# Mixture of experts on one core: token and gates travel with the scattered rows, and the two last blocks' rows are added into a zeroed array

## The edit

Each scattered row becomes four floats longer (516 instead of 512): a number that names the token, its position in `rows_dram`, and the token's two gates. The gates are for that computed by routing phase, on ScalarE and VectorE, and GpSimd writes the token number ahead of each tile's scatters. After the first expert's weights GpSimd computes from the tails of the two last blocks' rows one gate and one token number for each of their 256 rows. A third array in DRAM, `late_dram` (one row for each token and 128 spare ones, 3,328 KB), is zeroed behind the other two. Token rows whose result lies in one of the two last blocks are gathered from a zero row of `done_dram` instead; so all 24 gathers wait only for the store of the third block from the end. The last block but one is stored, read back, scaled by GpSimd and added by rows into `late_dram` with a scattering DMA that adds; the last block is scaled by ScalarE as it leaves PSUM and added in the same way, without a store of its own, behind the landing of the first. Then SyncE reads `late_dram` back in two halves (six tiles each) and VectorE adds it to the sums. ScalarE, no longer VectorE, scales the first of the gathered rows.

```diff
 
     CAP = TOK + P
     rr_dram = nc.dram_tensor("rr_dram", [S], F32, kind="Internal").ap()
-    rows_dram = nc.dram_tensor("rows_dram", [NE * CAP, DM], F32, kind="Internal").ap()
-    done_dram = nc.dram_tensor("done_dram", [NBLK * P, DM], F32, kind="Internal").ap()
+    rows_dram = nc.dram_tensor("rows_dram", [NE * CAP, DMX], F32, kind="Internal").ap()
+    done_dram = nc.dram_tensor("done_dram", [(NBLK + 1) * P, DM], F32, kind="Internal").ap()
+    late_dram = nc.dram_tensor("late_dram", [TOK + P, DM], F32, kind="Internal").ap()
+    late_d = late_dram[0:TOK].rearrange("(b p j) d -> b p j d", b=B, j=QT)
     done_blk = done_dram.rearrange("(b p) d -> b p d", p=P)
 
     with ExitStack() as ctx:
 
-        W_AT, X_AT, T_AT, C_AT = 0, 2 * 2 * SLOT * 4, 2 * 2 * SLOT * 4 + NT * DM * 4, 203 * 1024 + 256 + 128
-        ARENA = C_AT + 4 * 1024 + 320
+        W_AT, X_AT, T_AT, C_AT = 0, 2 * 2 * SLOT * 4, 2 * 2 * SLOT * 4 + NT * DMX * 4, 203 * 1024 + 576
+        ARENA = C_AT + 4 * 1024 + 288
         first = (nc.sbuf_base + 31) // 32 * 32
         ctx.enter_context(nc.sbuf_tensor("arena", [P, ARENA // 4], F32))
...
             load_out_weights(HALF0 - 1)
             sp.wait_ge(late_raw[HALF0 - 1], 16)
             sp.wait_ge(late_hi[HALF0 - 1], 16)
-            sp.dma_start(rows_dram.rearrange("(p b) (c d) -> p (b c) d", p=P, d=P),
-                         zero_row[:, None, :].broadcast_to([P, NE * CAP // P * KC, P])).then_inc(s_rows_zeroed, 16)
+            sp.dma_start(rows_dram.rearrange("(p b) w -> p (b w)", p=P).rearrange("p (c d) -> p c d", d=P + 1),
+                         zero_row[:, None, :].broadcast_to([P, NE * CAP // P * DMX // (P + 1), P + 1])).then_inc(s_rows_zeroed, 16)
             sp.dma_start(done_dram.rearrange("(p b) (c d) -> p (b c) d", p=P, d=P),
-                         zero_row[:, None, :].broadcast_to([P, NBLK * KC, P])).then_inc(s_done_zeroed, 16)
+                         zero_row[:, None, 0:P].broadcast_to([P, (NBLK + 1) * KC, P])).then_inc(s_done_zeroed, 16)
+            sp.dma_start(late_dram.rearrange("(p b) (c d) -> p (b c) d", p=P, d=P),
+                         zero_row[:, None, 0:P].broadcast_to([P, (TOK + P) // P * KC, P])).then_inc(s_late_zeroed, 16)
 
 
...
                 else:
                     if e == 2:
                         sp.wait_ge(s_routed, 1)
+                        sp.wait_ge(s_end_scattered, 16 * 2 * (NT - END))
+                        sp.wait_ge(s_mix_made, 1)
+                        last = last_block(sp)
+                        but_last = sp.value_load(tab_but[0:1, 0:1], min_val=NSURE - 2, max_val=NBLK - 2)
+                        for x, b in enumerate((but_last, last)):
+                            row = sp.value_load(tab_row[0:1, bass.ds(b, 1)], min_val=0, max_val=NE * CAP - P)
+                            sp.dma_start(late_meta[:, x, :], rows_dram[bass.ds(row, P), DM:DMX]).then_inc(s_late_meta, 16)
                     sp.wait_ge(s_w1_ready, e - 1)
                     h_end = sp.value_load(tab_hend[0:1, e - 2:e - 1], min_val=1, max_val=2 * NBLK + 1)
                     sp.wait_ge(s_bh_ready, h_end)
@@ -580,6 +614,11 @@
                 expert_raw(e, 3, at)
 
 
+            sp.wait_ge(s_stored, 16 * last)
+            sp.dma_start(late_y[:], done_blk[but_last]).then_inc(s_late_y, 16)
+            sp.wait_ge(s_late_added, 16 * 2)
+            for b in range(B):
+                sp.dma_start(y_late[:, b * QT:(b + 1) * QT, :], late_d[b]).then_inc(late_in[b], 16)
             for t in range(NT):
                 sp.wait_ge(s_mixed, t + 1)
...
                 pool.wait_ge(s_pos_made, phase_of(t) + 1)
                 if t == 0:
                     pool.wait_ge(s_rows_zeroed, 16)
+                pool.iota(X2[:, t, DM:DM + 1], pattern=[[0, 1]], base=TOK - t // QT * S - t % QT, channel_multiplier=-QT,
+                          allow_small_or_imprecise_dtypes=True).then_inc(s_meta_made, 1)
+                pool.wait_ge(s_meta_made, t + 1)
                 for c in range(2):
                     pool.indirect_dma_start(out=rows_dram, out_offset=bass.IndirectOffsetOnAxis(ap=pos[:, c, t:t + 1], axis=0),
...
                 scatter(t)
             for t in range(END, NT):
                 scatter(t)
+            def late_gates():
+
+                pool.wait_ge(s_late_meta, 32)
+                step = 0
+                for x in range(2):
+                    at, row, left = late_meta[:, x, 1:2], late_row[:, x:x + 1], late_meta[:, x, 0:1]
+                    t = [late_t[:, x, i:i + 1] for i in range(6)]
+                    pool.tensor_tensor(t[0], at, row, ALU.subtract).then_inc(s_late_calc, 1)
+                    pool.iota(t[3], pattern=[[0, 1]], base=0, channel_multiplier=1,
+                              allow_small_or_imprecise_dtypes=True).then_inc(s_late_calc, 1)
+                    pool.tensor_scalar(t[4], left, 0.0, None, ALU.is_equal).then_inc(s_late_calc, 1)
+                    pool.tensor_scalar(t[5], left, -1.0, float(TOK), ALU.mult, ALU.add).then_inc(s_late_calc, 1)
+                    pool.wait_ge(s_late_calc, step + 4)
+                    pool.tensor_scalar(t[1], t[0], 0.0, None, ALU.is_ge).then_inc(s_late_calc, 1)
+                    pool.tensor_scalar(t[2], t[0], float(P), None, ALU.is_lt).then_inc(s_late_calc, 1)
+                    pool.tensor_tensor(t[4], t[4], t[3], ALU.mult).then_inc(s_late_calc, 1)
+                    pool.wait_ge(s_late_calc, step + 7)
+                    pool.tensor_tensor(t[1], t[1], t[2], ALU.mult).then_inc(s_late_calc, 1)
+                    pool.tensor_tensor(t[0], t[5], t[4], ALU.add).then_inc(s_late_calc, 1)
+                    pool.wait_ge(s_late_calc, step + 9)
+                    pool.tensor_scalar(t[2], t[1], -1.0, 1.0, ALU.mult, ALU.add).then_inc(s_late_calc, 1)
+                    pool.wait_ge(s_late_calc, step + 10)
+                    pool.tensor_tensor(late_t[:, x, 1:3], late_t[:, x, 1:3], late_meta[:, x, 2:4], ALU.mult).then_inc(s_late_calc, 1)
+                    pool.wait_ge(s_late_calc, step + 11)
+                    pool.tensor_tensor(late_g[:, x:x + 1], t[1], t[2], ALU.add).then_inc(s_late_calc, 1)
+                    pool.tensor_scalar(late_id[:, x:x + 1], t[0], 0.0, None, ALU.add).then_inc(s_late_calc, 1)
+                    step += 13
+                pool.wait_ge(s_late_calc, step)
+
             for e in range(1, NE):
                 expert_weights(e)
+                if e == 1:
+                    late_gates()
+
+            def gather(t, k_):
+                to, signal = ((y_low[:, t, :], rows_in[t]), (y_high(t), rows_in[t]))[k_]
+                pool.indirect_dma_start(out=to, out_offset=None, in_=done_dram,
+                                        in_offset=bass.IndirectOffsetOnAxis(ap=pos_done[:, k_, t:t + 1], axis=0)
+                                        ).then_inc(signal, 16)
+
+            def add_block(x, rows):
+                pool.indirect_dma_start(out=late_dram, out_offset=bass.IndirectOffsetOnAxis(ap=late_id[:, x:x + 1], axis=0),
+                                        in_=rows, in_offset=None, compute_op=ALU.add).then_inc(s_late_added, 16)
 
             pool.wait_ge(s_done_pos, 1)
+            pool.wait_ge(s_mix_made, 1)
             pool.wait_ge(s_end_scattered, 16 * 2 * (NT - END))
             pool.wait_ge(s_done_zeroed, 16)
-
-            before_last = pool.value_load(tab_before[0:1, 0:1], min_val=1, max_val=NBLK)
-            pool.wait_ge(s_stored, 16 * before_last)
-            pool.tensor_tensor(spare[:, 0:1], minus1[:], half[:], ALU.add)
+            pool.wait_ge(s_late_zeroed, 16)
+            last = last_block(pool)
+            but_last = pool.value_load(tab_but[0:1, 0:1], min_val=NSURE - 2, max_val=NBLK - 2)
+            pool.wait_ge(s_stored, 16 * but_last)
+            pool.tensor_tensor(spare[:, 0:1], minus1, half, ALU.add)
             for t in range(NT):
-                pool.indirect_dma_start(out=y_low[:, t, :], out_offset=None, in_=done_dram,
-                                        in_offset=bass.IndirectOffsetOnAxis(ap=pos_done[:, 0, t:t + 1], axis=0)
-                                        ).then_inc(low_in[t], 16)
-
-            pool.wait_ge(s_w1_ready, NE)
-            pool.wait_ge(s_w2_ready, NE)
-            last = last_block(pool)
-            pool.wait_ge(s_stored, 16 * (last + 1))
-            pool.tensor_tensor(spare[:, 1:2], minus1[:], half[:], ALU.add)
-            for t in range(NT):
-                pool.indirect_dma_start(out=y_high[:, t, :], out_offset=None, in_=done_dram,
-                                        in_offset=bass.IndirectOffsetOnAxis(ap=pos_done[:, 1, t:t + 1], axis=0)
-                                        ).then_inc(high_in[t], 16)
+                gather(t, 0)
+                gather(t, 1)
+                if t == 6:
+                    pool.wait_ge(s_late_y, 16)
+                    pool.tensor_tensor(late_y[:], late_y[:], late_g[:, 0:1].broadcast_to([P, DM]), ALU.mult).then_inc(s_late_scaled, 1)
```

(147 more changed lines are left out.)

20 lines of the change are left out of this document (9 added, 11 removed).

## The program it belongs to

```python
x = attention(q, k, v, proj)            # bucketed attention, 1536 tokens x 512
h = x @ w_in                            # 512 x 2048
g = np.where(h >= 1, h, np.where(h <= -1, 0.0, (h + 1) ** 2 / 4))
x = g @ w_out
logits = x @ w_gate
noisy = logits + np.log1p(np.exp(x @ w_noise)) * noise
top2 = np.argpartition(-noisy, 2, axis=1)[:, :2]        # 2 of 8 experts for each token
top2_w = softmax(noisy at top2)                         # / (sum + 1e-9)
for e in range(8):
    for k in range(2):
        mask = top2[:, k] == e
        y = np.maximum(x[mask] @ w1[e], 0.0) @ w2[e]    # 512 -> 1024 -> 512
        out[mask] += top2_w[mask, k, None] * y
```

## Baseline

| | |
|---|---|
| time, median of 3 runs | 938.16 us (935.99 to 938.90) |
| the profiled execution: time, span | 937.73 us, 936.1 us |
| TensorE busy | 892.4 us, 95% of the span |
| VectorE, ScalarE, GpSimd busy | 372.5, 341.7, 353.5 us |
| granted TensorE clock, mean | 0.978 of full speed |
| chain that ended last | TensorE 89%, VectorE 3%, GpSimd 3%, issue 2% |
| DMA | 164.10 MB, mean 175 GB/s |
| zeroing of `rows_dram`, 26,624 KB | lands after 81.4 us |
| zeroing of `done_dram`, 7,936 KB | lands after 104.0 us |

### Its profile

How to read it: one execution, slowest core, us unless ns; L and a number is a source line. 1 busy time by engine, 2 the same in 40 slices (tenths; PEclk the granted TensorE clock), 3 DMA queues, 4 the chain that set the end, 5 groups by cost and what they waited for, 6 DMA issues and landing times.

```text
span 936.1 us, 13028 instructions
## 1 busy us (share of the span) xinstructions
PE 892.4 (95%) x4156; PEld 705.2 (75%) x4157; DVE 372.5 (40%) x655; ACT 341.7 (37%) x515; POOL 353.5 (38%) x260
## 2 busy tenths in 40 slices
PE   8999999999999999999999999999999999999960
PEld 6666777677667888888888877888888888888850
DVE  5566777777622223223322437322211222222234
ACT  3455555665443334434443342222222222222210
POOL 2113333310105742223422344530612656665555
PEclk9899999999999999999999999999999999999995
DMA  4236454522108799990100075842915799896558
GB/s 95 65 84 156 113 146 110 136 60 52 44 24 259 238 348 348 348 299 23 68 1 1 24 265 195 295 155 80 357 45 209 239 311 353 253 326 238 205 164 279
DMA packets 161169, 164.10 MB, mean 175 GB/s; under 512 B 47876, under 2 KB 117092, under 8 KB 161128
## 3 DMA queue, kind: packets, MB, share of 16 engines
q1 hardware_dynamic: 132856, 96.27, 33.8%
q0 software_dynamic: 19424, 52.43, 17.8%
q10 hardware_dynamic: 8848, 14.88, 4.7%
HBM read 108.35 MB, written 51.95 MB: 171 GB/s over the span
## 4 chain that ended last, share of the span: by engine, by line
PE 89%; DVE 3%; POOL 3%; issue 2%; ACT 1%; DMA 1%; POOLq 0%; ACTq 0%; DVEq 0%
PE ps_scores L1580 15%; PE ps_po L1604 15%; PE ps_po L1389 13%; PE ps_scores L1377 7%; PE ps_scores L1449 4%; PE ps_ab L1440 4%; PE ps_ab L1438 4%; PE ps_ab L1439 4%; PE ps_scores L1451 4%; PE ps_scores L1450 4%; PE ps_scores L1361 4%; PE ps_scores L1589 3%; PE ps_ab L1344 2%; PE ps_ab L1335 1%; POOL y_low L785 1%
## 5 line engine op out<-in xcount | busy, mean ns | idle before, releaser
L635 POOL TENSOR_TENSOR w_lo<-w_raw,w_hi 128x2048 fp32r<-128x2048 f32 (+1 forms) x44 | 166.7, 3789 | 153.6 <-DMA w_hi<-in_moe_w_dram 46.4
L1389 PE MATMUL ps_po<-probs,v_sums 128*128 128x258 f32 (+1 forms) x384 | 141.2, 491 | 1.6 <-ACT o_sums L845 1.6
L690 POOL TENSOR_TENSOR h_gate<-h_quad,h_over 128x512 f32<-128x512 f32 x48 | 61.7, 1286 | 155.3 <-ACT h_quad L874 155.0
L1036 DVE TENSOR_REDUCE row_max<-ps_scores 128x1 f32<-128x768 f32 x96 | 91.5, 956 | 66.5 <-PE ps_scores L1361 65.9
L1389 PEld LDWEIGHTS ps_po<-probs,v_sums 128*128 128x128 f32 x384 | 67.4, 191 | 60.1 <-issue 54.9
L1204 DVE TENSOR_SCALAR h_relu<-ps_scores 128x512 f32<-128x512 f32 x27 | 18.7, 691 | 224.9 <-PE ps_scores L1580 224.8
L833 ACT ACTIVATE probs<-ps_scores 128x768 f32<-128x768 f32 x96 | 77.7, 810 | 81.5 <-PE ps_scores L1377 81.5
L669 POOL TENSOR_TENSOR X_T<-o_sums,row_rinv 64x512 f32<-64x512 f32 (+1 forms) x32 | 34.2, 1087 | 149.6 <-DMA row_rinv<-rr_dram 149.5
L1604 PE MATMUL ps_po<-w_hi,h_T_hi 128*128 (+1 forms) x216 | 87.1, 403 | 0.0
L1580 PE MATMUL ps_scores<-w_hi,x_T_hi 128*128 (+1 forms) x216 | 84.9, 393 | 0.6 <-DVE x_T_lo L1199 0.6
L1580 PE MATMUL ps_scores<-w_hi,x_T_lo 128*128 (+1 forms) x216 | 84.7, 392 | 0.0
(11 more groups left out here) (214 smaller groups left out, 1527.8 us busy)
## 6 DMA issues: line engine op xcount, KB each, us to landing
w_raw<-in_moe_w_dram SPq DMA_DIRECT2D x32, 1024.0 KB, 7.4
w_hi<-in_moe_w_dram POOLq DMA_DIRECT2D x30, 1024.0 KB, 7.6
rows_dram<-zero_row SPq DMA_DIRECT2D x1, 26624.0 KB, 81.4
done_dram<-zero_row SPq DMA_DIRECT2D x1, 7936.0 KB, 104.0
x_rows<-rows_dram ACTq DMA_DIRECT2D x29, 256.0 KB, 5.4
done_dram<-y_rows ACTq DMA_DIRECT2D x27, 256.0 KB, 4.1
w_hi<-in_moe_w_in_dram POOLq DMA_DIRECT2D x8, 512.0 KB, 4.6
w_raw<-in_moe_w_in_dram SPq DMA_DIRECT2D x8, 512.0 KB, 3.9
```

Source lines behind the costliest of these rows:

```text
L635: return pool.tensor_tensor(w_lo[:, slot, bass.ds(at, n)], w_raw[:, slot, bass.ds(at, n)], w_hi[:, slot, bass.ds(at, n)].bitcast(F32), ALU ...
L1036: dve.reduce_max(mx[:, h % 2, t:t + 1], s_bank(s), AX_X).then_inc(s_max_made, 1)
L1389: ins = pe.matmul(ps_po[:, at:end], VS[:, n % 2, c, :], Pf[:, g % 3, at:end], start=(c == 0), stop=(c == QT - 1))
```

## A guess before measuring

TensorE was taken to bound the kernel until the last block, then a 31 us tail paced by GpSimd's 24 gathers. A span of about 937 to 938 plus 1.6 us gave 939.0 us, no change; range 932 to 946.

## On the chip

The kernel now needs 9.8% more time.

| | before | after |
|---|---|---|
| time, median | 937.21 us (4 runs) | 1027.92 us (1026.08 to 1030.03, 4 runs) |
| ratio, 95% interval | | 1.0976 (1.0959 to 1.0992) |
| profiled execution: time, span | 937.73, 936.1 us | 1026.08, 1024.4 us |
| start of the copy of the last block's result | 905.42 us | 990.73 us |
| from there to the end of the span | 30.7 us | 33.7 us |

What follows compares the result with a forecast made beforehand.

Steps and rivals of the forecast that it cites:

- about 1 us of VectorE's work: Ahead of the tail: about five more small operations per routing phase, 0.2 us each, cost some 1 us, partly hidden.
- The early start: Tail: gathers wait only for the store issued at 881.4 us, so begin near 884 instead of 896; 12 us gained.
- the price of the adding scatters: Tail: the first add's landing, then the second add, each priced like a gather at 4 to 5.3 us, reach 916.
- the case that they take 8 to 9 us: Tail: adding scatters, two in a row, land that slowly; about 946 us. Chance of any slower outcome 0.34.
- The first half of `late_dram`: Tail: read back after the second add near 916; at 7.4 us a megabyte, there near 924.
- VectorE's additions behind the first half: Tail: 12 additions and 4 sums at most 0.75 us each, 11 us by a bit less for the additions.
- the gathers be done 5.5 us earlier: Tail: the last gather issues near 923.5, so by the gathers alone the end would be about 932.
- an end at 937.5 us: Tail: first half there near 924, VectorE's 11 us behind it, and the store adding 2.6 us.

Runs made afterwards that it cites:

- pieces and placement mended: Kernel after the change, with rows_dram zeroed in 512 B pieces and the MLP and expert buffers and constants moved 64 B further on in SBUF; 942.86 us, ratio 1.0076.
- its three variants: Kernel before, rows_dram zeroed in pieces of 516 B, of 512 B shifted by 8 B, or of 576 B; 1014.3, 1040.6 and 936.7 us.

## Review

### Why the prediction was wrong

The forecast was 939.0 us, no change, with a range of 932 to 946 us; measured were 1027.9 us, 9.8% slower.

**The main cause was not in the forecast at all.** The token rows are scattered into an array in DRAM that has to be zeroed before. The change made its rows 516 floats long and, so that the count comes out even, zeroed it in pieces of 516 B instead of 512 B. Such pieces do not begin on 64-byte boundaries. The zeroing of 26.8 MB then landed 208.9 us after its issue instead of 81.4 us, GpSimd stood 82.2 us in front of its first scatter, and because it also makes a part of each MLP chunk, TensorE idled 75.0 us. With the pieces of 512 B put back in the changed kernel it took 949.7 us, 78.3 us less; with pieces of 516 B as the only edit to the kernel before, that one took 1014.3 us instead of 937.2. It is where the pieces lie, not their length: 512 B pieces shifted by 8 B gave 1040.6 us, 576 B pieces, each on a 64-byte boundary, 936.7 us. (Those three kernels ran once each; the kernel before varied by 3 us.) Pieces on multiples of 16 or 32 B were not tried, so how fine a boundary is still fast stays open.

**The step that failed** is the one that took everything ahead of the tail as about 1 us of VectorE's work. The forecast looked at what the engines do in the routing phases and did not name the zeroing, which was in the diff and in the table of times, so it put its change at nothing. That zeroing had landed near 396 us, and GpSimd first needed it at 438 us: a margin of 42 us on 81. The new one took 127.5 us longer, and of that 82.2 us became GpSimd's wait and 75.0 us TensorE's.

The Trainium skill, "DMA: Bandwidth & Descriptors", section "Specifications", gives 512 B as the least transfer for full rate and says that below it there is a read-modify-write. Pieces of 516 B pass that rule, and the runs show them at 136 GB/s against 348: here the measurement decides, the size alone is not enough.

Where a piece starts matters among multiples of 64 B too, if less: 348 GB/s for 512 B pieces on multiples of 256 B, 268 when they begin 128 B off one (both in the changed kernel with pieces and placement mended), and 300 for 576 B pieces on multiples of 64 B; per piece 1.47, 1.91 and 1.92 ns. The Trainium skill, "DMA: Bandwidth & Descriptors", section "How a descriptor splits into AXI transactions", says of reads that every transaction of a descriptor has to start on a multiple of 256 B, so that a descriptor which begins off one starts with a transaction from the multiple below. By that rule, as an estimate, the first of these pieces takes two transactions and the other two take three, and the runs, which write, agree. The pieces shifted by 8 B would take three as well and took 4.19 ns, so that rule does not explain the large loss. What the memory does with such a write no run here shows.

**A second miss: where buffers stand in SBUF.** The longer rows moved the buffers of TensorE's activation operands (not those of the weights) by 192 B, off a multiple of 128 B. That made each expert block 12.47 us instead of 12.39 and the MLP's 48 chunks 5.7 us longer in sum. Moving the buffers, and the constants with them, by 64 B more in the kernel with 512 B pieces gave 942.9 us instead of 949.7: 6.8 us, of which 0.5 us can be the difference between the two chips. The forecast had no term for it.

**The start of the experts** was priced at about 1 us of small operations on VectorE. Between the MLP's last chunk and the first block's result lie 38.6 us with pieces and placement mended instead of 35.4 before, so the term was 3.2 us. The part that the forecast had is there and was sized well: the five new operations of a routing phase take 0.8 us in VectorE's row, and TensorE waits for VectorE behind them. What it left out is the rest. TensorE waits 1.6 us longer for the scattered rows (2.9 against 1.3 us), and its granted clock then stands at 0.50 (1.2 GHz) for 6.8 us instead of 3.4, so that VectorE waits 0.7 us for a matmul which before had been there in time. The last scatter ahead of it lands 8.0 us after its issue instead of 6.2, with rows that mostly begin off the 64-byte boundary; that this is the reason is argued from the zeroing's runs, not shown by itself.

**The tail came out near its number, in part by luck.** The early start was right: the first gather was issued 9.0 us ahead of the copy of the last block's result before and 21.6 us ahead after, the 12 us of the forecast. So was the price of the adding scatters, 4 to 5.3 us each: they took 4.9 and 5.0, and the case that they take 8 to 9 us, said to be the strongest threat, did not come. The first half of `late_dram` was forecast 18.6 us behind the copy and was there after 18.2, but by two errors that cancel: the second add had landed 9.0 us behind the copy, not near 10.6, and the half is 1.5 MB, priced like a transfer of 1 MB at 7.4 us, and took 9.2. The whole tail was forecast at 32.1 us and took 33.7, against 30.7 before, but the path that ends last is another. The forecast had VectorE's additions behind the first half set the end, and the gathers be done 5.5 us earlier. In the trace the last gather is issued even earlier than forecast (14.9 us behind the copy, not 18.1), yet takes 11.6 us instead of about 5, and VectorE waits for it: the 3.1 MB that are read back and the last gathers are in the DMA engines together, and the forecast had no term for that. With most of that read left out, the gathers take 5 us, the tail takes 27.2 us, and the kernel 936.1 us against 935.9 for the kernel before. So even then the change only breaks even: what the tail gains, the start of the experts loses.

The sum itself was also loose: its terms (an end at 937.5 us, up to 1 us for VectorE, 1.6 us between span and time) give 939.1 to 940.1 us, and the forecast says 939.0. Beside a miss of 89 us this does not matter.

So of 90.7 us, 78.3 are the pieces of the zeroing, 6.8 the placement in SBUF, and the rest, 5.6 to 6.9 us depending on which chip's median of before is taken, is the tail (3.0 us) and the later start of the experts (3.2 us).

### What to carry to other kernels

When rows in DRAM grow by a few words, look at every transfer that touches the array, the one that clears it too, and ask on which boundary each contiguous piece now begins; here it was enough to zero the same bytes in pieces of 512 B and one rest, and that saved 78 us. Padding the rows to a multiple of 64 B would align the scattered rows as well; that was not tried. A transfer with no wait behind it in the profile has a margin, and the margin is a number to be written into the sum. When a buffer grows in SBUF, keep what lies behind it on the boundary that it had: moved by 192 B, the buffers cost 6.8 us with no wait anywhere to show it, only a longer distance between equal blocks. And a longer wait of TensorE can cost more than its length: look at the granted clock behind it.

### What the runs showed of the hardware

- Writes from SBUF to DRAM, zeroing with 128 partitions: 348 GB/s with pieces of 512 B that begin on multiples of 512 B, 300 GB/s with 576 B on multiples of 64 B, 306 GB/s with 512 B on multiples of 128 B (348 on multiples of 256 B and 268 between them; 291 in all where the row of zeros that is read lay 64 B off a multiple of 128 B in SBUF), 136 GB/s with 516 B on multiples of 4 B, 123 GB/s with 512 B on multiples of 8 B that are 8 B off the 64-byte boundary. The DMA engines show as fully busy in all of them, so the busy share does not tell a slow write from a full one; bytes per second do.
- TensorE's distance between equal blocks repeats to 0.01 us over kernels (12.39 to 12.40 us in the kernel before, its three variants and the two kernels with the buffers back on a multiple of 128 B; 12.47 us in the two with the buffers moved by 192 B), so that a loss of 0.6% in its pace can be read from one trace.
- A scattering DMA that adds 128 rows of 2 KB into DRAM landed 4.9 to 5.0 us after its issue, where gathers of as many rows took 3.5 to 5.0 us ahead of the read back and 8.7 to 12.1 us beside it.
- TensorE's granted clock at the start of the experts: with a wait of 2.2 to 4.0 us for the rows it stood at 0.50 for 6.8 us (four kernels); with a wait of 1.0 to 1.3 us for 3.4 us in two kernels and not at all in two.
